# Running-order scale pieces, a slot loop in five rounds of three turns, and guarded overflow loops

### What is the reference?

```python
def _attn_ref(q, k, v):                      # [4, 8, 576, 64]
    ...
    rel = pos[:, None] - pos[None, :]
    mask_plain = (rel >= 0) & (rel < 32)
    mask_dil = (rel >= 0) & (rel < 32 * 4) & (rel % 4 == 0)
    ...                                      # masked softmax, heads 0-3 plain, 4-7 dilated
    return np.matmul(attn, v)

def _moe_ref(x, w_gate, w_output_gate, w1, w2):   # x [2304, 512], 8 experts, F = 1024
    logits = x @ w_gate
    e_idx = np.argmax(logits, axis=1)
    ...                                      # gate_w: softmax of logits at e_idx
    eom = 1.0 / (1.0 + np.exp(-(x @ w_output_gate)))
    for e in range(E):
        mask = e_idx == e
        ...
        h = np.maximum(x[mask] @ w1[e], 0.0)
        ye = h @ w2[e]
        out[mask] = gate_w[mask, None] * eom[mask, e, None] * ye
    return out

def _moe2_ref(x, w_in, w_out):               # [512, 2048], [2048, 512]
    h = x @ w_in
    g = np.maximum(h, 0.0) + np.log1p(np.exp(-np.abs(h)))
    return g @ w_out

def reference(**kwargs):
    attn_out = _attn_ref(...)
    x = attn_out.transpose(0, 2, 1, 3).reshape(B * S, H * D)
    x = _moe_ref(x=x, ...)
    return _moe2_ref(x=x, ...)
```

### What was edited?

The scale pieces' table is laid out as piece, block, token column, so that VectorE writes it in running order and TensorE reads its columns with a stride. TensorE's fourteen turns become five rounds of three turns, and a round is entered only if the kind of its first turn isn't unused; `kinds_i` has fifteen entries, filled with the mark for unused before the routing writes its first thirteen. SyncE, ScalarE and VectorE enter the loop over overflow slots only if the number used is over zero.

```diff
--- before.py
+++ after.py
@@ -43,6 +43,8 @@
 ENTRY, UNUSED = len(SIZES), 2 * len(SIZES)
 OVER = (N - SLOT) // SLOT
 SLOTS = E + OVER
+ROUND = 3
+ROUNDS = (SLOTS + 1 + ROUND - 1) // ROUND
 BLOCKS = (SLOTS + 1) * TPS
 FC1, FC2 = F1 // P, F2 // P
 GROUPS = N // SLOT
@@ -97,7 +99,7 @@
         used_i = sb(ctx, "used_i", [1, 1], I32)
         expert_i = sb(ctx, "expert_i", [1, SLOTS], I32)
         start_i = sb(ctx, "start_i", [1, SLOTS], I32)
-        kinds_i = sb(ctx, "kinds_i", [1, SLOTS], I32)
+        kinds_i = sb(ctx, "kinds_i", [1, ROUND * ROUNDS], I32)
         w_hi = sb(ctx, "w_hi", [P, RING, WCOLS], F32R)
         w_lo = sb(ctx, "w_lo", [P, RING, WCOLS], F32R)
         raw_at = nc.sbuf_base
@@ -157,7 +159,7 @@
         in_block = sb(early, "in_block", [P, BLOCKS, NT], F16)
         block_token = sb(early, "block_token", [P, BLOCKS, NT], F16)
         scale_piece = sb(early, "scale_piece", [P, PIECES, NT], BF16)
-        block_scale = sb(early, "block_scale", [P, NT, PIECES, BLOCKS], BF16)
+        block_scale = sb(early, "block_scale", [P, PIECES, BLOCKS, NT], BF16)
         source = sb(early, "source", [P, BLOCKS])
         early.close()
 
@@ -307,9 +309,10 @@
             used = overflow_slots(sp)
             with sp.Fori(1, E) as slot:
                 slot_weights(slot)
-            with sp.Fori(0, OVER) as n:
-                with sp.If(n < used):
-                    slot_weights(n + E)
+            with sp.If(used > 0):
+                with sp.Fori(0, OVER) as n:
+                    with sp.If(n < used):
+                        slot_weights(n + E)
 
 
             for v in range(TAIL):
@@ -368,6 +371,7 @@
             step(nc.gpsimd.iota(token_no[:, :], [[1, NT]], base=-MIDDLE_TOKEN, channel_multiplier=NT,
                                 allow_small_or_imprecise_dtypes=True))
             step(nc.gpsimd.iota(token_ids[:, :], [[P, NT]], base=0, channel_multiplier=1))
+            step(nc.gpsimd.memset(kinds_i[:, :], UNUSED))
             step(nc.gpsimd.memset(not_first[:, :, :], 1.0))
             nc.gpsimd.memset(not_first[:, :, 0:1], 0.0).then_inc(consts_ready, 1)
 
@@ -583,7 +587,7 @@
                 pe.wait_ge(block_scales, 1)
                 for t in range(NT):
                     last = nc.tensor.matmul(scale_ps[:, 0:PIECES * BLOCKS], place_onehot[:, :, t].bitcast(BF16),
-                                            block_scale[:, t, :, :].rearrange("p c b -> p (c b)"),
+                                            block_scale[:, :, :, t],
                                             start=(t == 0), stop=(t == NT - 1))
                 last.then_inc(scales_summed, 1)
 
@@ -664,7 +668,7 @@
                 p1(0)
                 p1(1)
                 p2(0)
-                pe.reg_load(next_kind, kinds_i[0:1, bass.ds(turn % SLOTS, 1)])
+                pe.reg_load(next_kind, kinds_i[0:1, bass.ds(turn, 1)])
                 p1(2)
                 p1(3)
 
@@ -682,8 +686,7 @@
                     with pe.Fori(0, HALF) as half:
                         half_slot_products(turn, half, parity, SIZES[n])
 
-            pe.reg_mov(next_kind, ENTRY)
-            with pe.Fori(0, SLOTS + 1) as turn:
+            def one_turn(turn):
                 pe.reg_mov(kind, next_kind)
                 for n in range(len(SIZES)):
                     of_size(turn, n)
@@ -694,6 +697,12 @@
                     first_transposes()
                     pe.wait_ge(sizes_ready, 2)
                     pe.reg_load(next_kind, kinds_i[0:1, 0:1])
+
+            pe.reg_mov(next_kind, ENTRY)
+            with pe.Fori(0, ROUNDS) as turns:
+                with pe.If_lt(next_kind, UNUSED):
+                    with pe.Fori(0, ROUND) as n_turn:
+                        one_turn(turns * ROUND + n_turn)
             used = overflow_slots(pe)
 
             def chunk(f):
@@ -868,9 +877,10 @@
             used = overflow_slots(act)
             with act.Fori(0, E) as slot:
                 slot_parts(slot)
-            with act.Fori(0, OVER) as n:
-                with act.If(n < used):
-                    slot_parts(n + E)
+            with act.If(used > 0):
+                with act.Fori(0, OVER) as n:
+                    with act.If(n < used):
+                        slot_parts(n + E)
 
 
             def group_rows_hi(g):
@@ -1078,7 +1088,7 @@
             step(V.tensor_copy(scale_piece[:, 1, :], R["rest"][:, :]))
             step(V.tensor_tensor(R["rest"][:, :], R["rest"][:, :], scale_piece[:, 1, :], ALU.subtract))
             step(V.tensor_copy(scale_piece[:, 2, :], R["rest"][:, :]))
-            V.tensor_tensor(block_scale[:, :, :, :].rearrange("p t c b -> p c b t"),
+            V.tensor_tensor(block_scale[:, :, :, :],
                             in_block[:, :, :].bitcast(BF16).unsqueeze(1).to_broadcast([P, PIECES, BLOCKS, NT]),
                             scale_piece[:, :, :].unsqueeze(2).to_broadcast([P, PIECES, BLOCKS, NT]), ALU.mult
                             ).then_inc(block_scales, 1)
@@ -1169,7 +1179,7 @@
                                  ALU.subtract, ALU.is_ge))
             step(V.scalar_tensor_tensor(SL["kind"][:, :], SL["unused"][:, :], float(UNUSED), SL["kind"][:, :],
                                         ALU.mult, ALU.add))
-            V.tensor_copy(kinds_i[:, :], SL["kind"][0:1, :]).then_inc(sizes_ready, 1)
+            V.tensor_copy(kinds_i[:, 0:SLOTS], SL["kind"][0:1, :]).then_inc(sizes_ready, 1)
             for j in range(TPS):
                 scale_first(j)
             split_lo(0, 1)
@@ -1201,9 +1211,10 @@
             used = overflow_slots(dve)
             with dve.Fori(0, E) as slot:
                 slot_parts(slot)
-            with dve.Fori(0, OVER) as n:
-                with dve.If(n < used):
-                    slot_parts(n + E)
+            with dve.If(used > 0):
+                with dve.Fori(0, OVER) as n:
+                    with dve.If(n < used):
+                        slot_parts(n + E)
 
 
             def group_rows_lo(g):
```

### What did one profiled run look like?

The page is one execution under the profiler, slowest core; times in us unless marked ns, Lnnn a source line. Parts: engine busy times, 40 slices in busy tenths (PEclk is TensorE's granted clock), DMA queues, the critical chain, the costliest instruction groups (busy, mean ns, idle before and its releaser), DMA issues.

```text
span 829.2 us, 14116 instructions
## 1 busy us (share of the span) xinstructions
PE 764.2 (92%) x4658; PEld 689.3 (83%) x4659; DVE 451.8 (54%) x910; ACT 398.7 (48%) x1014; POOL 240.2 (29%) x217
## 2 busy tenths in 40 slices
PE   4999996179999999999679999999999999999996
PEld 3667665179999999999679999999989999999995
DVE  7885986974665677767463343334343334334332
ACT  3895894024554556655463353344335335335332
POOL 6220220643675568877830010010001001001001
PEclk9999998579999999999989999999999999999998
DMA  9657302154564566775400000000000000000000
GB/s 253 169 163 267 129 0 115 48 183 139 186 206 140 181 194 214 230 218 179 127 27 1 1 38 0 0 25 13 0 0 38 0 0 38 0 0 38 0 0 38
DMA packets 27258, 74.55 MB, mean 90 GB/s; under 512 B 4112, under 2 KB 12320, under 8 KB 26720
## 3 DMA queue, kind: packets, MB, share of 16 engines
q1 hardware_dynamic: 20624, 53.52, 20.3%
q0 software_dynamic: 5744, 16.02, 6.3%
q10 hardware_dynamic: 864, 4.72, 1.4%
HBM read 64.79 MB, written 9.45 MB: 90 GB/s over the span
## 4 chain that ended last, share of the span: by engine, by line
PE 86%; DVE 7%; issue 2%; DMA 2%; ACT 1%; SPq 1%; DVEq 0%; POOL 0%; ACTq 0%
PE bank L616 12%; PE bank L618 12%; PE bank L617 12%; PE bank L640 8%; PE bank L642 8%; PE bank L638 8%; PE bank L631 4%; PE bank L629 4%; PE bank L630 4%; PE bank L495 4%; PE bank L519 2%; PE bank L532 2%; PE bank L505 2%; DMA v_sb<-vw 2%; PE bank L602 1%
## 5 line engine op out<-in xcount | busy, mean ns | idle before, releaser
L1226 DVE SCALAR_TENSOR_TENSOR g_sb<-bank,soft 128x384 f32<-128x384 f32 x96 | 53.5, 557 | 235.8 <-ACT soft L898 235.8
L894 ACT ACTIVATE soft<-bank 128x384 f32<-128x384 f32 x96 | 47.2, 492 | 209.3 <-PE bank L618 209.3
L467 POOL DMA_INDIRECT out<-y_sb,out_rows_i x18 | 17.5, 970 | 383.4 <-ACT y_sb L905 379.8
L1089 DVE TENSOR_TENSOR w_lo<-raw,w_hi 128x1024 fp32r<-128x1024 f32 x68 | 93.8, 1380 | 51.3 <-ACT w_hi L815 46.3
L616 PE MATMUL bank<-x_parts,w_hi 128*128 (+1 forms) x352 | 111.5, 317 | 2.9 <-issue 1.5
L618 PE MATMUL bank<-x_parts,w_lo 128*128 (+1 forms) x352 | 110.8, 315 | 0.0
L617 PE MATMUL bank<-x_parts,w_hi 128*128 (+1 forms) x352 | 110.8, 315 | 0.0
L815 ACT ACTIVATE w_hi<-raw 128x1024 fp32r<-128x1024 f32 x68 | 71.8, 1058 | 50.5 <-PE bank L631 48.4
L629 PE MATMUL bank<-h_hi,w_hi 128*128 128x384 f32 (+3 forms) x256 | 80.7, 315 | 1.9 <-DVE h_lo L1109 1.9
L402 POOL TENSOR_SCALAR xs_sb<-landing,row_scale 128x256 f32<-128x256 f32 x48 | 62.2, 1304 | 65.1 <-PE bank L602 65.1
L752 ACT ACTIVATE probs<-bank,neg_max 96x128 f32<-96x128 f32 x192 | 67.3, 365 | 24.7 <-DVE neg_max L940 24.6
(11 more groups left out here) (200 smaller groups left out, 1791.7 us busy)
## 6 DMA issues: line engine op xcount, KB each, us to landing
raw<-we SPq DMA_DIRECT2D x64, 512.0 KB
x_tokens<-x_sb ACTq DMA_DIRECT2D x6, 768.0 KB, 5.1
v_sb<-vw SPq DMA_DIRECT2D x4, 1024.0 KB, 13.0
raw_m<-wm POOLq DMA_DIRECT2D x8, 512.0 KB, 5.0
raw<-wm SPq DMA_DIRECT2D x8, 512.0 KB
q_sb<-qT SPq DMA_DIRECT2D x4, 768.0 KB, 8.4
k_sb<-kT SPq DMA_DIRECT2D x8, 384.0 KB, 10.4
v_sb<-vw SPq DMA_DIRECT2D x4, 512.0 KB, 5.3
```

Of the source, the lines that this page charges most:

```text
L1089: nc.vector.tensor_tensor(w_lo[:, r, :], raw[:, r, :], w_hi[:, r, :].bitcast(F32), ALU.subtract).then_inc(w_lo_done, 1)
```

### What were the times without the change?

| | before |
|---|---|
| median of 3 runs | 826.28 us (826.01 to 826.34) |
| the profiled execution | 831.0 us, span 829.2 us |
| TensorE matmul busy | 764.2 us (92%) |
| VectorE busy | 451.8 us (54%) |
| ScalarE busy | 398.7 us (48%) |
| GpSimd busy | 240.2 us (29%) |
| mean granted TensorE clock | 0.966 |
| routing, 137 to 150 us | TensorE 2.33 us busy, VectorE 11.16 us |
| routing, 150 to 161 us | TensorE 0.13 us busy, VectorE 10.81 us |
| 161 to 180 us | TensorE 11.48 us busy, VectorE 15.81 us |
| change-over, 407 to 419 us | TensorE 0.21 us busy, VectorE 3.51 us, ScalarE 3.09 us |

### Did it help?

The edit saved 1.4% of the run time.

The changed kernel takes 814.31 us (median of 4 runs, 813.04 to 816.74) against 826.31 us (4 runs) for the kernel before, a ratio of 0.9858 (95% interval 0.9832 to 0.9884). By the interval that is 9.6 to 13.9 us faster. The profiled execution of after has a span of 813.5 us, that of before 829.2 us. The two spans differ by more than the medians, so they can't be subtracted to size the gain: in the profiled execution of before the routing came 2.4 us later than in some others, and TensorE's wait before the last stage was 1.9 us longer than in two other kernels that differ only in the routing (11.79 against 9.89 us). What follows measures each stage from an instruction at its start.

What follows compares the result with a forecast made beforehand. The prediction placed the gain where TensorE isn't the limit, in the routing and before the last stage: 826.3 - 8.5 - 3.5 + 0.5 = 814.8 us. It forecast 814.5 us, range 811.5 to 818.5.

Steps and rivals of the forecast that it cites:

- The multiply would fall to 1.4 to 1.6 us: Routing, VectorE working alone: writing the scale pieces in running order cuts 9.97 us to 1.4 to 1.6, saving 8.4 to 8.6.
- The gather would shrink with the multiply: Routing: a GpSimd gather, stretched to 9.18 us by the same stretch, should shrink too, so its rows don't become the next wait.
- TensorE's strided sums would cost 0 to 1 us: Routing: TensorE's 18 sums, 2.11 us nearly covered by VectorE work, now read with a stride; 0 to 1 us allowed.
- The overflow loops of ScalarE and VectorE set the change-over: Slots to last stage: one test replacing the loop over five unused rounds gives 2.5 to 4.5 us, likeliest 3.5.
- TensorE's unused turns lie inside the same wait: Slots to last stage: leaving two rounds of three unentered pays only by keeping TensorE off the shortened path.
- the way into new code: Before the last stage: the rest of ScalarE's 6.87 us idle time, beyond the loop's share, which stays.
- The outer loop would cost 0.5 us: TensorE's turns: the outer loop and compound turn number add register instructions in three rounds, which queued matmuls should hide; 0.5 us charged.

### Why was the prediction right, and which of its steps were wrong?

The forecast was 814.5 us (811.5 to 818.5) and the kernel takes 814.31 us. That the two are so close is luck: one step had the mechanism wrong and gave 3.2 us more than forecast, and two smaller terms were mis-sized the other way.

The main cause of the gain is in two places. The order in which VectorE writes the scale pieces gives 7.10 us: a kernel with that alone took 819.88 us, a ratio of 0.9914. The rest comes at the change from the expert slots to the last stage, and there mainly from TensorE no longer stepping through five unused turns: its wait there fell by 6.69 us, 4.55 us of it by that alone. With TensorE's rounds of three turns alone the kernel took 823.65 us (0.9963), with the guards over the other engines' overflow loops alone 826.57 us (1.0003, no change), with both 822.66 us (0.9940).

- **The multiply would fall to 1.4 to 1.6 us and its gain would stay.** Right: 9.97 to 1.34 us, and the seven slots behind it took 196.20 us, against 196.23 us in a kernel with the old multiply. It is the write order: only the order of the table differs between the two forms, and with the gather beside it held back the old form still took 9.97 us. Per element that is 4.4 ns against 0.59 ns (9.97 and 1.34 us over 2,268). The Trainium skill, page "VectorE: DVE Perf Modes", section "Mode 2×_1P — pack two bf16 into one 32-bit read", says that two neighbouring 16-bit values can be handled in a cycle if every step is one, and section "Mode 1× (REGULAR) — the baseline" that other strides get one in a cycle. The trace agrees in direction; by that rule the gain would be at most a factor of two, and it was 7.4, so the measurement decides.
- **The gather would shrink with the multiply.** Right: 9.18 to 1.03 us, and it never became the next wait. The Trainium skill, page "SBUF — State Buffer", section "Who interferes with whom", says that a VectorE instruction with two SBUF inputs contends with a GpSimd instruction that reads SBUF, and that the one that starts first blocks the other. By that rule the gather that began 1.14 us after the multiply would be held to the multiply's end and the one that began before it would not: the trace has the earlier one at 1.16 us, and the later one until 161.16 us, 0.35 us after the multiply ended. The rule would also have the multiply wait for the earlier gather, which began 0.32 us before it and overlapped it by 0.84 us. That is not seen: the multiply began 0.04 us after VectorE's instruction before it and took 9.97 us, as it did with no gather near it. Whether the later gather was held on reading its indices or on something else no run here separates.
- **TensorE's strided sums would cost 0 to 1 us, and the sum counted nothing.** Mis-sized: the 18 matmuls grew from 2.11 to 4.34 us, and VectorE, whose other work hid the first 2.11 us, waited 1.58 us. So the routing gave 7.10 us, where 8.5 us was in the sum.
- **The overflow loops of ScalarE and VectorE set the change-over; TensorE's unused turns lie inside the same wait.** This step was wrong. TensorE's unused turns were the longer of the two. In the kernel with the guards alone, VectorE's rows for the last stage were ready 5.33 us before TensorE began, and TensorE's 9.89 us of idle time has nothing before it but its own issue. With its loop cut to nine turns and the guards in, the idle time was 3.20 us and the kernel took 819.45 us (0.9908): 6.7 us for five turns, so at least 1.3 us each (at least, since TensorE then waited for VectorE). The two waits ran side by side, the longer one 4.55 us over the other. That is why the guards alone gave nothing, the rounds alone 4.55 us of change-over, and the guards 2.14 us on top of the rounds; together 6.69 us (9.69 to 3.00 us), where 3.5 us was forecast.
- **Why the profile misled.** In the one execution that the page shows, ScalarE idled 6.87 us before the last stage, and TensorE's 11.79 us wait ended with VectorE. In three other profiled executions with those same loops (the scale pieces alone, the rounds alone, the gathers held back) ScalarE idled 2.13 us each time. In the two of them without TensorE's rounds, TensorE idled 9.89 us with only its own issue before it. If its turns took as long in the one execution of before, ScalarE and VectorE were 1.9 us later still in that one, and the wait that the page named was not the usual last one. Why those two engines were slow in that stretch is not shown. The forecast also let a part of ScalarE's idle time stay, as the way into new code; with the guards it fell to 0.19 us, so nearly nothing of it stayed. Nor did the page show how long TensorE's own turns took, since branches and register instructions don't count as busy; the forecast took them for short without a row to say so.
- **The outer loop would cost 0.5 us.** Mis-sized: the seven slots took 197.3 us with rounds and 196.2 us with a plain loop of nine turns, 1.1 us. Of it 0.42 and 0.58 us fall on the two ends of rounds inside the slots, so it is not the turn number, paid in every turn, that costs. The times of two kernels that differ only in this (822.66 and 819.45 us, each beside its own runs of before) put it at 2.6 us, with intervals that overlap; the traces show no more than the 1.1 us.

Together: 7.10 us for the routing, 6.69 us for the change-over, 0.3 to 1.0 us for a last stage that ran 409.8 us in place of 410.1 to 410.8 us, less 1.1 us for the rounds, is 13.0 to 13.7 us by the traces. The medians say 12.0 us, with 9.6 to 13.9 us by the interval, and the fastest runs of each kernel are 13.0 us apart (826.01 and 813.04 us). Against the forecast, the routing gave 1.4 us less and the outer loop cost 0.6 us more, and the change-over gave 3.2 us more. Why the last stage itself ran shorter wherever both waits were gone is not shown.

One thing is left open: what makes an unused turn cost over a microsecond. A turn tests six kinds and jumps over six bodies. The Trainium skill, page "Runtime: NRT & Kernel Launch", section "Instruction fetch mechanics", says that a taken branch out of the loaded window has to fetch its target first. That fits the measured 1.3 us a turn, and the 0.42 and 0.58 us at the ends of rounds, but no run here varied the length of the bodies, so it is not shown.

### What carries over to other kernels?

When a wait ends at an engine, look for a second engine that reaches the same point only slightly earlier or, in another execution, later; two parallel costs must both be removed, and a part that measures nothing alone (1.0003) can be worth 2 us in the trace beside its partner. A loop over turns that may be unused isn't free on TensorE, though its branches are not shown as busy: here it cost at least 1.3 us a turn. Skip the unused turns as a block, and expect to pay about half a microsecond at each end of a round. When a strided write is moved to a reader, count what the reader pays: here 8.63 us were taken from VectorE and 1.5 us of them came back through TensorE.

### What did the runs show of the hardware?

- Writing 2-byte products with a step of 252 bytes cost VectorE 4.4 ns an element, running order 0.59 ns.
- A matmul of 126 bf16 columns read with a step of 36 bytes went at 241 ns (4.34 us over 18), the same columns in a row at 117 ns (2.11 us over 18), both times at the lower of TensorE's two clocks, 1.2 GHz (a granted share of 0.50 over the 18 matmuls, in either trace). The weights had the 36-byte step in both.
- A GpSimd gather issued during VectorE's long multiply lasted until 0.4 us after its end (9.18 to 9.19 us long in five executions).
- The same routing multiply began between 148.35 and 153.51 us in eight profiled executions, though nothing ahead of it differs but one small GpSimd fill. A single span is good to a few microseconds only; the routing and slot intervals of kernels alike in that stage agreed to about 0.1 us, but for the late copies of ScalarE in the one trace of the kernel before.
